# Causal mask of a chunked linear recurrence: from one VectorE multiply per score bank to a ScalarE copy and a GpSimd select in place

## The chip, the cores and the metric

The kernel runs on one core of a Trainium2 chip. The metric is the time of one launch on the device, in microseconds (us), lower is better. All data are fp32. Chunks, batches and experts below are all worked by that one core, one after the other.

## What is computed

Three layers follow one another. The first is a gated linear recurrence over 768 steps for 4 x 8 heads of width 48; the second is a dense mixture of eight experts whose weights come from a Sinkhorn balancing; the third is a top-2 mixture with gathered tokens.

```python
for t in range(S):                       # S = 768, B = 4, H = 8, D = 48
    state = alpha[:, :, t, :, None] * state + np.einsum('bhd,bhe->bhde', k[:, :, t], v[:, :, t])
    y[:, :, t] = np.einsum('bhd,bhde->bhe', q[:, :, t], state)
...
x = _moe_ref(x=y_rows, **moe_kwargs)     # 3072 tokens, 8 experts, all of them for each token
return _moe2_ref(x=x, **moe2_kwargs)     # top 2 of 8 experts
```

The change touches the first layer alone.

## The kernel before

The recurrence is worked in chunks of 128 steps: 6 chunks (`c`) in each of 4 batches (`b`), 24 in all (`i = b * 6 + c`). In a chunk the decay products (`decay`, `inv`) scale queries and keys (`q_dec`, `k_dec`); the scores within the chunk are then one matrix product per head, whose entries with a key later than the query have to be zero, and what comes from earlier chunks is a product with the running `state`. The eight heads lie as 4 groups (`G`) of 2 (`HALVES`, at partitions 0 and 64), so the scores of a chunk fill two PSUM banks of 128 x 512: for each of the 2 halves, 4 groups of 128 x 128, keys on the partitions and queries along a row.

Every engine has a program of its own, written out by hand, and they meet by semaphores only. Batch 0 and batch 3 are unrolled, batches 1 and 2 are a hardware loop. In iteration `c` of a batch each engine does, in this order:

- TensorE (PE; `batch`, L1046): `scores(c+1)`, which is the turning of the decayed keys (`turn_keys`, L1003, waits for `k_dec`) and the 8 score products (L1014); `turn(i-1)` of the finished rows (L986); `keys_values(c+1)` (L1042), which is not there in c = 4; `outputs(c)` (L1029 with the state, L1032 with `probs`), which has no state part in c = 0; `gate(i-1)` (L994). In the last batch, c = 5 has no scores.
- VectorE (DVE; `batch`, L709): `update(c)` of the state (L703, L705; not in c = 5); `mask(c)` (L690): the two score banks are multiplied by the 0/1 matrix `causal` into `probs`; `prepare(c+2)`: two scans (L677, L683), a reciprocal (L680) and two multiplies (L679 `q_dec`, L685 `k_dec`). `prepare(c+2)` waits until `outputs(c-1)` is done.
- ScalarE (ACT; `batch`, L509): `copy_keys(c+1)` (L501), `feed(i-1)` (L487, L488: the turned rows), `single_queries(c+2)` (L506), the rows `y` out of PSUM (L523, waits for `outputs(c)`), `take_logits(i-1)` (L494).
- GpSimd (POOL; `batch`, L375): `total_decay(c+1)` (L366, waits for `k_dec(c+1)`) and `low_part(i-1)` (L372, waits for L488). In the last batch it also splits the first half of the first expert's weights into a high and a low part: `split_hi` (L401) after c = 3, `split_lo` (L407) after c = 4.
- SyncE (SP) loads the chunks, three buffers deep.

The names of the semaphores that matter are `s_dec` (k_dec ready), `s_sc` (scores ready), `s_pr` (probs ready), `s_y` (outputs of a chunk done), `s_spl` (weight parts ready). On TensorE the score products of chunk `i` wait for `s_pr` of chunk `i-2`, and the outputs of chunk `i` for `s_pr` of chunk `i`:

```python
pe.wait_ge(s_pr, i - 1 + PRIMED)      # L1011, scores
...
pe.wait_ge(s_pr, i + 1 + PRIMED)      # L1021, outputs
```

After the last chunk TensorE goes straight on to the dense experts (L1093 up, L1102 down), whose first step waits for `s_spl`.

Of the kernel before, what the change touches and what calls it, by code (L numbers as in the profile page):

```python
# [7 lines left out]
ALU = mybir.AluOpType  # L8
# [5 lines left out]
P = 128  # L14
C = S // P
GP = P + 1
G = H // 2
# [44 lines left out]
def recurrence_and_experts(nc, qka, v, wts, w_route, w_noisy, noise, out):  # L62
# [4 lines left out]
    with ctx:  # L67
# [9 lines left out]

        causal = sb("causal", [P, P])
        ident = sb("ident", [P, P])
# [88 lines left out]
        s_qone = sem("single_queries_copied")  # L168
        s_sc = sem("scores_ready")
        s_pr = sem("probs_ready")  # L170
        s_kt = sem("k_turned")
# [163 lines left out]
        def _(pool):  # L335
            pool.sem_inc(s_spl, PRIMED)
            pool.sem_inc(s_free, 2)
            pool.memset(q_one[:], 0.0)
            pool.sem_inc(s_xs, PRIMED)
            pool.memset(zero[:], 0.0)  # L340
            pool.memset(causal[:], 1.0)
            pool.memset(ident[:], 0.0)
# [8 lines left out]
            pool.wait_ge(s_pool, 1)  # L351

            pool.affine_select(out=causal[:], in_=causal[:], compare_op=ALU.is_ge, fill=0.0,
                               base=0, pattern=[[1, P]], channel_multiplier=-1)

# [13 lines left out]
            def low_part(i, p):  # L369
# [3 lines left out]
                                   x_hi[:, :, bass.ts(i, P)].bitcast(FP32), ALU.subtract).then_inc(s_xs, 1)  # L373

            def batch(b, first, last):  # L375
                for c in range(C):
                    i = b * C + c
                    if c + 1 < C - 1:
                        total_decay(b, c + 1)
                    elif c + 1 == C and not last:  # L380
                        total_decay(b + 1, 0)
                    if not (first and c == 0):
                        low_part(i - 1, (c - 1) % 2)
                    if last and c == C // 2:
                        split_hi(0, 0, 0, True)
                    if last and c == C // 2 + 1:
                        split_lo(0, 0, 0)
# [25 lines left out]

            total_decay(0, 0)
            batch(0, True, False)
            with pool.Fori(1, B - 1) as b:
# [60 lines left out]
        def _(act):  # L477
# [19 lines left out]
            def copy_keys(b, c):  # L497
# [3 lines left out]
                act.activation(k_row[:, c % 2], ps_krow[:], ACT.Copy).then_inc(s_kr, 1)  # L501

            def single_queries(b, c):
                act.wait_ge(s_qd, b * C + c + 1)
# [4 lines left out]
            def batch(b, first, last):  # L509
                for c in range(C):  # L510
# [9 lines left out]
                    elif not last:  # L520
                        single_queries(b + 1, c + 2 - C)
                    act.wait_ge(s_y, i + 1 + PRIMED)
                    act.activation(xrow[:, p], ps_y[:, 0:DM], ACT.Copy).then_inc(s_xr, 1)  # L523
# [6 lines left out]
            copy_keys(0, 0)  # L530
            single_queries(0, 1)
            batch(0, True, False)
            with act.Fori(1, B - 1) as b:
# [118 lines left out]
        def _(dve):  # L652
            for primed in (s_st, s_ac, s_pr, s_gl):
                dve.sem_inc(primed, PRIMED)
# [31 lines left out]

            def mask(i, p):
                dve.wait_ge(s_sc, i + 1)
                for r in range(2):
                    ins = dve.tensor_tensor(probs[:, p, r], ps_scores[p][r][:].rearrange("p (g t) -> p g t", g=G),  # L690
                                            causal[:].unsqueeze(1).to_broadcast([P, G, P]), ALU.mult)
                ins.then_inc(s_pr, 1)

            def update(b, c):
# [14 lines left out]
            def batch(b, first, last):  # L709
                steps.at(b * (PREPARED * C + UPDATED * (C - 2)) + 2 * PREPARED)  # L710
                for c in range(C):
                    i, p = b * C + c, c % 2
                    if c < C - 1:
                        update(b, c)
                    mask(i, p)
                    if c < C - 2:
# [577 lines left out]
```

## Time and profile before

| | |
|---|---|
| three timed runs | 2430.59, 2431.70, 2435.38 us (median 2431.7) |
| profiled execution | its span from first to last instruction is 2430.9 us; no other time of its own is given, and it lies between the first two runs |
| TensorE | busy 2351.5 us, 97% of the span |
| VectorE, ScalarE, GpSimd | busy 45%, 29%, 20% of the span |
| recurrence | TensorE's first matmul at 12.77 us, its first of the dense experts at 180.31 us |

How to read it: over the whole span the kernel is a TensorE kernel. The recurrence is 7% of it, and the shares over the whole say nothing about it; the views of the stretch from 10 to 190 us have to be read by themselves. In the rows of a timeline a run of like instructions is merged, and consecutive matmuls overlap by their pipeline, so that the distance from start to start tells what a group costs.

### The profile page before, as it was taken

To read this page: it belongs to the slowest core of one execution; us is meant where nothing else is said; L and a number is where in the kernel's file an instruction comes from. 1 tells how busy PE (TensorE), PEld (TensorE's weight loads), DVE (VectorE), ACT (ScalarE), POOL (GpSimd) and SP (SyncE) were. 2 spreads that over 40 slices of the span, in tenths; PEclk is the share of its full clock that TensorE was granted. 3 is DMA by queue.
4 is the path that set the end of the run, shared out by engine and by line. 5 is a ranking of instruction groups with operands and counts; after the bars stand their busy time and mean duration, and the time that the engine had idled before them with its cause. 6 is when DMAs were issued, how large, how long until landed. Compare 5 with 4: busy or idle time off the path is not lost.

```text
span 2430.9 us, 41892 instructions
## 1 busy us (share of the span) xinstructions
PE 2351.5 (97%) x14791; PEld 2345.7 (96%) x14791; DVE 1090.8 (45%) x1929; ACT 695.2 (29%) x1247; POOL 486.8 (20%) x307
## 2 busy tenths in 40 slices
PE   7999999999999999999999999999993999999998
PEld 7999999999999999999999999999893999999998
DVE  8982444433333233333323333333453666666664
ACT  3541111111111111111111111111441555555554
POOL 3333202022020120201202102022135232322222
PEclk9999999999999999999999999999995999999999
DMA  6561000000000000000000000000322677777775
GB/s 143 123 184 52 26 0 26 0 26 26 0 26 0 26 26 0 26 0 26 26 0 26 0 26 26 0 26 3 62 30 82 189 228 221 226 214 228 217 229 134
DMA packets 49057, 178.04 MB, mean 73 GB/s; under 512 B 15328, under 2 KB 33760, under 8 KB 39040
## 3 DMA queue, kind: packets, MB, share of 16 engines
q1 hardware_dynamic: 34592, 153.15, 20.4%
q0 software_dynamic: 14432, 24.44, 4.4%
q8 instruction: 21, 0.34, 0.1%
q14 instruction: 12, 0.10, 0.0%
HBM read 154.12 MB, written 23.45 MB: 73 GB/s over the span
## 4 chain that ended last, share of the span: by engine, by line
PE 91%; DVE 5%; issue 2%; DMA 1%; ACT 0%; POOL 0%; another core or an unknown queue 0%; DVEq 0%; ACTq 0%; SPq 0%; POOLq 0%
PE bank L1102 44%; PE bank L1093 43%; PE bank L1014 1%; DVE inv L683 1%; PE bank L1222 1%; DVE decay L677 1%; PE bank L1032 1%; DVE probs L690 1%; PE bank L1161 1%; DMA slots<-record,places 0%; PE bank L1155 0%; ACT xrow L553 0%; PE bank L1029 0%; PE bank L1042 0%; DVE q_dec L679 0%
## 5 line engine op out<-in xcount | busy, mean ns | idle before, releaser
L1102 PE MATMUL bank<-w_hi,h_hi 128*128 128x384 f32 x2032 | 686.4, 338 | 2.9 <-issue 2.9
L1102 PE MATMUL bank<-w_lo,h_hi 128*128 128x384 f32 x2032 | 680.9, 335 | 0.0
L1102 PE MATMUL bank<-w_hi,h_lo 128*128 128x384 f32 x2032 | 680.1, 335 | 0.0
L541 ACT ACTIVATE h_hi<-bank 128x384 fp32r<-128x384 f32 x512 | 251.5, 491 | 1320.7 <-PE bank L1093 1319.6
L1093 PE MATMUL bank<-x_hi,w_hi 128*128 (+1 forms) x1536 | 515.7, 336 | 0.0
L1093 PE MATMUL bank<-x_hi,w_lo 128*128 (+1 forms) x1536 | 514.7, 335 | 0.0
L1093 PE MATMUL bank<-x_lo,w_hi 128*128 (+1 forms) x1536 | 514.7, 335 | 0.0
L759 DVE SCALAR_TENSOR_TENSOR h_lo<-bank,h_hi 128x384 fp32r<-128x384 f32 x512 | 284.7, 558 | 381.4 <-ACT h_hi L541 368.7
L770 DVE SCALAR_TENSOR_TENSOR acc<-bank,route,acc 128x384 f32 (+1 forms) x336 | 186.8, 612 | 574.1 <-PE bank L1102 573.8
L1102 PEld LDWEIGHTS bank<-w_hi,h_hi 128*128 128x128 f32 x2032 | 382.5, 188 | 3.4 <-issue 3.4
L1102 PEld LDWEIGHTS bank<-w_lo,h_hi 128*128 128x128 f32 x2032 | 382.6, 188 | 0.0
L1102 PEld LDWEIGHTS bank<-w_hi,h_lo 128*128 128x128 f32 x2032 | 382.1, 188 | 0.0
L401 POOL TENSOR_TENSOR w_hi<-raw,zero 128x1536 fp32r<-128x1536 f32 x36 | 100.0, 2777 | 1307.1 <-PE bank L1102 1300.4
L1093 PEld LDWEIGHTS bank<-x_hi,w_hi 128*128 128x128 f32 x1536 | 288.3, 188 | 0.1
L1093 PEld LDWEIGHTS bank<-x_hi,w_lo 128*128 128x128 f32 x1536 | 288.3, 188 | 0.0
L1093 PEld LDWEIGHTS bank<-x_lo,w_hi 128*128 128x128 f32 x1536 | 288.3, 188 | 0.0
L940 DVE TENSOR_TENSOR w_lo<-raw,w_hi 128x1536 fp32r<-128x1536 f32 x120 | 208.1, 1755 | 57.0 <-ACT w_hi L611 57.0
L1093 PE MATMUL bank<-xg_hi,w_hi 128*128 128x256 f32 x744 | 210.8, 283 | 1.3 <-DVE xg_lo L947 1.3
L1093 PE MATMUL bank<-xg_hi,w_lo 128*128 128x256 f32 x744 | 210.8, 283 | 0.0
L1093 PE MATMUL bank<-xg_lo,w_hi 128*128 128x256 f32 x744 | 210.8, 283 | 0.0
L611 ACT ACTIVATE w_hi<-raw 128x1536 fp32r<-128x1536 f32 x120 | 175.2, 1485 | 0.0
L958 DVE SCALAR_TENSOR_TENSOR h_lo<-bank,h_hi 128x256 fp32r<-128x256 f32 x248 | 105.4, 425 | 148.0 <-ACT h_hi L628 148.0
(156 smaller groups left out, 1956.3 us busy)
## 6 DMA issues: line engine op xcount, KB each, us to landing
raw<-wts SPq DMA_DIRECT2D x78, 1536.0 KB, 7.1
qka_sb<-qka SPq DMA_DIRECT2D x48, 290.2 KB, 4.9
out_dram<-zrow SPq DMA_DIRECT2D x1, 5376.0 KB, 17.7
v_sb<-v SPq DMA_DIRECT2D x24, 192.0 KB, 2.5
x<-acc SPq DMA_DIRECT2D x8, 576.0 KB
xg<-x,slot_in POOLq DMA_INDIRECT x62, 6.0
out_dram<-ys,slot_out POOLq DMA_INDIRECT x62, 6.8
x<-zrow SPq DMA_DIRECT2D x1, 768.0 KB, 18.5
```

Source lines behind the costliest of these rows:

```text
L401: pool.tensor_tensor(hi[:], raw[:, PARTS[m]], zero[:].to_broadcast([P, (W1C, W2C)[m]]), ALU.add).then_inc(s_pool, 1)
L541: act.activation(h_hi[:, f], ps_h[f][:, 0:TW], ACT.Relu).then_inc(s_hh, 1)
L611: act.activation(split[half][m][0][:], raw2[:, half, PARTS[m]], ACT.Copy).then_inc(s_wh, 1)
L677: steps.link(dve.tensor_tensor_scan(flat(decay[:, n]), flat(qka_sb[:, n, 0]), flat(first_ones[:]), 0.0, ALU.mult, ALU.add))
L683: steps.link(dve.tensor_tensor_scan(flat(inv[:])[:, ::-1], ahead[:, G * GP:0:-1], flat(last_inv[:])[:, ::-1], 0.0, ALU.mult, ALU.add))
L690: ins = dve.tensor_tensor(probs[:, p, r], ps_scores[p][r][:].rearrange("p (g t) -> p g t", g=G), causal[:].unsqueeze(1).to_broadcast([P, G ...
L759: dve.scalar_tensor_tensor(h_lo[:, f], ps_h[f][:, 0:TW], 0.0, h_hi[:, f].bitcast(FP32), ALU.max, ALU.subtract).then_inc(s_hl, 1)
L770: dve.scalar_tensor_tensor(acc[:, t], ps_o[s][:, 0:DM], route[:, t, bass.ds(e, 1)], acc[:, t], ALU.mult, ALU.add).then_inc(s_ac, 1)
L940: dve.tensor_tensor(lo[:], raw2[:, half, PARTS[m]], hi[:].bitcast(FP32), ALU.subtract).then_inc(s_wl, 1)
L958: dve.scalar_tensor_tensor(h_lo[:, f, 0:RW], ps_h[f][:, 0:RW], 0.0, h_hi[:, f, 0:RW].bitcast(FP32), ALU.max, ALU.subtract).then_inc(s_rl, 1)
L1093: mm = pe.matmul(ps_h[f][:, 0:width], w, x, start=(n == 0), stop=(n == len(todo) - 1))
L1102: mm = pe.matmul(ps_o[s][:, 0:DM], hx, w, start=(first and n == 0), stop=(last and n == 2))
```

## The change

ScalarE gets `copy_scores(b, c)`: it waits for the scores of a chunk and copies both banks to `probs` with an activation each. GpSimd gets `mask(b, c)`: it waits for those copies (`s_sw`, new) and runs an `affine_select` in place on each half, which keeps an entry where the query's number is not below the key's and writes 0 elsewhere. VectorE loses its `mask`, and the matrix `causal` goes. ScalarE does `copy_scores(c+1)` in iteration `c`, between `single_queries(c+2)` and the copy of the rows `y`; GpSimd does `mask(c+1)` at the end of iteration `c`.

```diff
+            def mask(b, c):
+                pool.wait_ge(s_sw, b * C + c + 1)
+                pool.sem_inc(s_mark, 1)
+                for r in range(2):
+                    ins = pool.affine_select(out=probs[:, c % 2, r], in_=probs[:, c % 2, r], compare_op=ALU.is_ge,
+                                             fill=0.0, base=0, pattern=[[0, G], [1, P]], channel_multiplier=-1)
+                ins.then_inc(s_pr, 1)
...
                         total_decay(b + 1, 0)
                     if not (first and c == 0):
                         low_part(i - 1, (c - 1) % 2)
+                    if c + 1 < C:
+                        mask(b, c + 1)
+                    elif not last:
+                        mask(b + 1, 0)
                     if last and c == C // 2:
                         split_hi(0, 0, 0, True)
...
+            def copy_scores(b, c):
+                act.wait_ge(s_sc, b * C + c + 1)
+                for r in range(2):
+                    ins = act.activation(probs[:, c % 2, r], ps_scores[c % 2][r][:].rearrange("p (g t) -> p g t", g=G),
+                                         ACT.Copy)
+                ins.then_inc(s_sw, 1)
...
                         single_queries(b + 1, c + 2 - C)
+                    if c + 1 < C:
+                        copy_scores(b, c + 1)
+                    elif not last:
+                        copy_scores(b + 1, 0)
                     act.wait_ge(s_y, i + 1 + PRIMED)
...
-            def mask(i, p):
-                dve.wait_ge(s_sc, i + 1)
-                for r in range(2):
-                    ins = dve.tensor_tensor(probs[:, p, r], ps_scores[p][r][:].rearrange("p (g t) -> p g t", g=G),
-                                            causal[:].unsqueeze(1).to_broadcast([P, G, P]), ALU.mult)
-                ins.then_inc(s_pr, 1)
...
                     if c < C - 1:
                         update(b, c)
-                    mask(i, p)
```

Before the first batch ScalarE also does `copy_scores(0, 0)` and GpSimd `mask(0, 0)`, and `s_pr` is primed by GpSimd.

What stands in a row on GpSimd, in chunks 0 to 3 of batch 0 (`own`, `decay` make `totals`; `x_lo` is `low_part`), before:

```order
L366 TENSOR_TENSOR totals<-own,decay 128x384 x3
L372 TENSOR_TENSOR x_lo<-xT,x_hi 128x3x128
L366 TENSOR_TENSOR totals<-own,decay 128x384
L372 TENSOR_TENSOR x_lo<-xT,x_hi 128x3x128
L366 TENSOR_TENSOR totals<-own,decay 128x384
```

and with the change:

```order
L363 TENSOR_TENSOR totals<-own,decay 128x384
L377 AFFINE_SELECT probs<-probs 128x512 x2
L363 TENSOR_TENSOR totals<-own,decay 128x384
L377 AFFINE_SELECT probs<-probs 128x512 x2
L363 TENSOR_TENSOR totals<-own,decay 128x384
L369 TENSOR_TENSOR x_lo<-xT,x_hi 128x3x128
L377 AFFINE_SELECT probs<-probs 128x512 x2
L363 TENSOR_TENSOR totals<-own,decay 128x384
L369 TENSOR_TENSOR x_lo<-xT,x_hi 128x3x128
L377 AFFINE_SELECT probs<-probs 128x512 x2
```

The two selects of a chunk stand right ahead of the next `totals`, which in program order now waits behind them.

On VectorE in chunks 1 and 2 of batch 0, before:

```order
L703 TENSOR_TENSOR stsum<-state,bank 128x384
L705 TENSOR_TENSOR state<-stsum,totals 128x384
L690 TENSOR_TENSOR probs<-bank,causal 128x512 x2
L677 SCALAR_TENSOR_TENSOR decay<-qka_sb,first_ones 128x516
L679 TENSOR_TENSOR q_dec<-qka_sb,decay 128x512
L680 RECIPROCAL last_inv<-decay 128x4
L683 SCALAR_TENSOR_TENSOR inv<-qka_sb,last_inv 128x516
L685 TENSOR_TENSOR k_dec<-qka_sb,inv 128x512
```

and with the change:

```order
L719 TENSOR_TENSOR stsum<-state,bank 128x384
L721 TENSOR_TENSOR state<-stsum,totals 128x384
L700 SCALAR_TENSOR_TENSOR decay<-qka_sb,first_ones 128x516
L702 TENSOR_TENSOR q_dec<-qka_sb,decay 128x512
L703 RECIPROCAL last_inv<-decay 128x4
L706 SCALAR_TENSOR_TENSOR inv<-qka_sb,last_inv 128x516
L708 TENSOR_TENSOR k_dec<-qka_sb,inv 128x512
```

The two multiplies from PSUM are gone from between the update and the scans; nothing else of VectorE's order changes, and TensorE's does not change at all.

## Rows read from the trace of the kernel before

**Rows 1.** Busy time by stage; then PE clock, DMA share, GB/s.

```profile
20.00:60.00 40.00, 38.83 (x321) 38.62 (x320) 38.83 (x53) 18.05 (x36) 11.34 (x10) 0.91 0.50 111
60.00:100.00 40.00, 39.96 (x363) 39.87 (x362) 38.46 (x51) 20.75 (x43) 12.65 (x11) 1.00 0.53 121
```

**Rows 2.** Timeline of TensorE: where chunks start, start us, us, idle before.

```profile
24.67 0.66 PE L1003 MATMUL bank<-ident,k_dec 128*128 128x128 f32 x4 [0.96 <-DVE k_dec L685]
...
33.08 0.63 PE L1003 MATMUL bank<-ident,k_dec 128*128 128x128 f32 x4
...
52.77 1.10 PE L1003 MATMUL bank<-ident,k_dec 128*128 128x128 f32 x4 [0.20 <-DVE k_dec L685]
...
61.17 0.64 PE L1003 MATMUL bank<-ident,k_dec 128*128 128x128 f32 x4
...
67.03 0.63 PE L1003 MATMUL bank<-ident,k_dec 128*128 128x128 f32 x4
...
70.48 0.39 PE L1029 MATMUL bank<-state,q_dec 128*128 128x96 f32 x2
...
73.77 0.63 PE L1003 MATMUL bank<-ident,k_dec 128*128 128x128 f32 x4
...
126.17 0.65 PE L1003 MATMUL bank<-ident,k_dec 128*128 128x128 f32 x4
...
132.96 0.66 PE L1003 MATMUL bank<-ident,k_dec 128*128 128x128 f32 x4 [0.78 <-DVE k_dec L685]
...
159.25 0.66 PE L1003 MATMUL bank<-ident,k_dec 128*128 128x128 f32 x4
...
168.68 0.96 PE L1003 MATMUL bank<-ident,k_dec 128*128 128x128 f32 x4 [2.51 <-DVE k_dec L685]
...
176.68 0.52 PE L986 MATMUL bank<-ident,xrow 128*128 128x128 f32 x3 [0.36 <-ACT logits L494]
...
180.31 0.42 PE L1093 MATMUL bank<-x_hi,w_hi 128*128 128x384 f32 x1
```

**Rows 3.** Timeline of VectorE: masks a batch apart, and `k_dec` in three chunks.

```profile
103.94 0.69 DVE L685 TENSOR_TENSOR k_dec<-qka_sb,inv 128x512 f32<-128x512 f32 x1
...
105.82 1.28 DVE L690 TENSOR_TENSOR probs<-bank,causal 128x512 f32<-128x512 f32 x2
...
110.36 1.31 DVE L685 TENSOR_TENSOR k_dec<-qka_sb,inv 128x512 f32<-128x512 f32 x1
...
146.26 1.28 DVE L690 TENSOR_TENSOR probs<-bank,causal 128x512 f32<-128x512 f32 x2
...
165.57 3.05 DVE L685 TENSOR_TENSOR k_dec<-qka_sb,inv 128x512 f32<-128x512 f32 x1
```

**Rows 4.** Timeline of GpSimd: a select, and its work of the recurrence.

```profile
6.14 0.29 POOL L356 TENSOR_SCALAR_AFFINE_SELECT below<-ones 128x128 f32<-128x128 f32 x1
...
109.77 1.35 POOL L372 TENSOR_TENSOR x_lo<-xT,x_hi 128x384 f32 x1 [3.17 <-ACT x_hi L488]
111.83 0.83 POOL L366 TENSOR_TENSOR totals<-own,decay 128x384 f32<-128x384 f32 x1 [0.71 <-DVE k_dec L685]
...
164.40 3.67 POOL L401 TENSOR_TENSOR w_hi<-raw,zero 128x1536 fp32r<-128x1536 f32 x1
174.06 0.99 POOL L372 TENSOR_TENSOR x_lo<-xT,x_hi 128x384 fp32r<-128x384 f32 x1 [5.99 <-ACT x_hi L488]
175.01 3.43 POOL L407 TENSOR_TENSOR w_lo<-raw,w_hi 128x1536 fp32r<-128x1536 f32 x1
```

**Rows 5.** Timeline of ScalarE in chunk 1 of batch 2.

```profile
109.61 1.27 ACT L506 ACTIVATE q_one<-q_dec 48x512 f32<-48x512 f32 x2
112.22 0.49 ACT L523 ACTIVATE xrow<-bank 128x384 f32<-128x384 f32 x1 [1.34 <-PE bank L1032]
```

**Rows 6.** Groups by line from 0 to 210 us: busy us, mean ns, idle before.

```profile
L690 DVE TENSOR_TENSOR probs<-bank,causal 128x512 f32<-128x512 f32 x48 | 30.7, 678 | 1.9 <-PE bank L1014 1.9
...
L501 ACT ACTIVATE k_row<-bank 128x512 f32<-128x512 f32 x24 | 14.3, 597 | 16.8 <-PE bank L1003 16.8
```

More of the change, by code:

```diff
@@ L75, in sem @@
             return ctx.enter_context(nc.semaphore(name))
-        causal = sb("causal", [P, P])
         ident = sb("ident", [P, P])
@@ L169, in recurrence_and_experts @@
         s_sc = sem("scores_ready")
+        s_sw = sem("scores_copied")
         s_pr = sem("probs_ready")
@@ L336, in _ @@
             pool.sem_inc(s_spl, PRIMED)
+            pool.sem_inc(s_pr, PRIMED)
             pool.sem_inc(s_free, 2)
@@ L340, in _ @@
             pool.memset(zero[:], 0.0)
-            pool.memset(causal[:], 1.0)
             pool.memset(ident[:], 0.0)
@@ L351, in _ @@
             pool.wait_ge(s_pool, 1)
-            pool.affine_select(out=causal[:], in_=causal[:], compare_op=ALU.is_ge, fill=0.0,
-                               base=0, pattern=[[1, P]], channel_multiplier=-1)
             pool.affine_select(out=below[:], in_=ones[:], compare_op=ALU.is_gt, fill=0.0,
@@ L414, in _ @@
             total_decay(0, 0)
+            mask(0, 0)
             batch(0, True, False)
@@ L531, in _ @@
             single_queries(0, 1)
+            copy_scores(0, 0)
             batch(0, True, False)
@@ L652, in _ @@
         def _(dve):
-            for primed in (s_st, s_ac, s_pr, s_gl):
+            for primed in (s_st, s_ac, s_gl):
                 dve.sem_inc(primed, PRIMED)
@@ L711, in batch @@
                 for c in range(C):
-                    i, p = b * C + c, c % 2
                     if c < C - 1:
                         update(b, c)
-                    mask(i, p)
                     if c < C - 2:
```

## The prediction

> **What bounds the kernel now.** I read the busy shares first. TensorE is busy for 97% of the span, but that is the dense and the gathered experts; the change lies in the recurrence, 168 of 2431 us, so I read that stretch alone. There two engines are full at once: from 60 to 100 us TensorE is busy for 39.96 of 40 us and VectorE for 38.46, while ScalarE has 20.75 and GpSimd 12.65 [rows 1]. Busy shares can't say which of two full engines holds the other, so next comes TensorE's timeline, chunk start by chunk start. It shows a fixed pattern: a full chunk takes 73.77 - 67.03 = 6.74 us, the one whose outputs have no state part (c = 0) 67.03 - 61.17 = 5.86, the one without keys times values (c = 4) 132.96 - 126.17 less its wait of 0.78, that is 6.01 [rows 2]. A batch of six therefore costs TensorE 4 x 6.74 + 5.86 + 6.01 = 38.8 us when nothing holds it. VectorE's own rate is nearly the same: from the mask of one chunk to that of the sixth after it 146.26 - 105.82 = 40.44 us, without a pause in between [rows 3]. TensorE lives on a lead that it loses slowly, and now and then waits for `k_dec`.
>
> So the prize is not the whole of VectorE's time (the masks are 30.7 us [rows 6]) but only what TensorE loses above its pattern. Chunk by chunk [rows 2]: 0.96 us ahead of chunk 1 of batch 0; 0.20 at 52.77, and that chunk then takes 61.17 - 52.77 = 8.40 instead of 6.74, 1.66 more; 0.78 at 132.96; chunk 3 of batch 3 takes 168.68 - 159.25 = 9.43, 2.69 more than 6.74 (2.51 of it the wait for `k_dec`); chunk 4 behind it 176.68 - 168.68 = 8.00, of which 0.36 is a wait for the logits, so 1.63 more than its 6.01. The 1.66 and the 1.63 are no waits: each comes right behind a wait for `k_dec`, with the matmuls themselves slower, and the mean granted clock of the stage that holds the first is 0.91 where the next has 1.00 [rows 1]; some of the time ran at 1.2 instead of 2.4 GHz. The long wait at 168.68 has a cause of its own: VectorE's `k_dec` took 3.05 us there, since GpSimd was splitting weights (3.67 us from 164.40) [rows 3, 4].
>
> **The change, part by part.**
>
> VectorE loses two multiplies a chunk, 1.28 us each pair [rows 3], some 7.7 us a batch: 40.44 becomes 32.8 before anything is added.
>
> ScalarE gains two copies a chunk. The nearest row is `k_row`, also 128 x 512 out of PSUM, 597 ns [rows 6]: 1.2 us a chunk, 29 us in all. They come behind the single queries, and there ScalarE now idles 1.34 us until the outputs are done [rows 5]. They fit that hole; in chunks 0 and 4, which are shorter, they push the copy of the rows `y` by up to 0.9 us, and TensorE needs that one only some 2.3 us into the next chunk. I cost this at nothing. If the cover went, 1.2 us a chunk would be late there.
>
> GpSimd gains two selects of 128 x 512 a chunk. No row has that size. The select of 128 x 128 took 0.29 us [rows 4]; four times that is 1.16, the upper end. From 384 to 1536 elements a two-input operation here grew from 0.99 to 3.43 us, 2.1 ns an element [rows 4]; at half of it for one input the select would take 0.29 + 384 x 1.05 = 0.69, the lower end. I take 0.9, an estimate between. GpSimd then works 0.83 + 1.0 + 1.8 = 3.6 us a chunk of 38.8 / 6 = 6.5 [rows 4]: not full.
>
> What it costs VectorE is the turn-taking. `k_dec` takes 0.69 us alone (103.94) and took 1.31 at 110.36, beside an `x_lo` that takes 0.99 alone: 0.62 us more, the length of `x_lo` less 0.37. `split_hi`, at most 3.67 us long, made it 3.05, 2.36 more [rows 3, 4]. The multiply out of PSUM never showed such a stretch (mean 678 ns in 48 [rows 6]), and that is the one that leaves. If a select costs VectorE 0.9 - 0.37 = 0.53, all twelve of a batch add 6.4: 32.8 + 6.4 = 39.2 at most, and 37.3 if seven in ten meet. TensorE's 38.8 is then the bound, or within 0.4 us a batch of it. The Trainium skill (SBUF — State Buffer, "Who interferes with whom") speaks against the change here: a VectorE instruction with two SBUF inputs and a GpSimd instruction that reads SBUF exclude each other, and the later one blocks until the first ends. By that rule, taken to the letter, the sum would have the whole 0.9 for each select that VectorE meets, and the trace agrees with it in kind, not in size: 0.62 us for an `x_lo` of 0.99. What a charge of the whole length comes to is worked out below, from rows, as the second rival.
>
> The mask becomes late instead of early. The copies end about 0.5 us before the next chunk starts (ScalarE's row copy at 112.22, the chunk at 126.17 - 2 x 6.74 = 112.69 [rows 2, 5]), the selects 1.8 later, or 3.0 later where a scan and a multiply go between. Outputs begin 70.48 - 67.03 = 3.45 us into a chunk [rows 2], so 0.9 us are left; in chunk 4, without keys times values, they begin 0.7 earlier, and I charge 0.15 a batch, 0.6 in all. The score products wait for the mask of two chunks before, which is long done. `totals` on GpSimd is queued behind the selects, some 2 to 3 us into the chunk; its update needs keys times values too, at 3.5. SyncE's loads wait for `k_dec` and only come earlier. Dropping `causal` takes its fill and select from GpSimd's start (0.29 us the select [rows 4]), hidden behind the first load.
>
> The last batch is a place of its own. `split_hi` now comes after the selects, so some 8 us into chunk 3, when `k_dec` of chunk 5 (ready about 5 us into it) is past: the 2.51 us wait and its slow clock go. But GpSimd then has in a row: select to 8.0, `split_hi` 2.8, `x_lo` 1.0, selects 1.8, `split_lo` 3.43 [rows 4], with small waits to 17.15 us after the start of chunk 3. TensorE's outputs of chunk 5, which now have no scores ahead of them, want the last mask at 13.4 and get it at 13.75, and the dense experts want `split_lo` at about 16.6 and get it at 17.15: 0.55 us lost, 0.35 of it already at the outputs.
>
> At the start VectorE is 1.2 us earlier with `k_dec` of chunk 2, but the first selects and `totals` fall on its scans (0.5 + 0.45): 0.3 of the 0.96 us are won.
>
> **The sum.** Won: 0.20 + 1.66 + 0.78 + 2.69 + 1.63 + 0.3 = 7.26. Lost: 0.6 + 0.55 = 1.15. Net 6.1 us. The profiled span of 2430.9 would be 2424.8; the median of the three runs lies 0.8 above that span, so 2431.7 - 6.1 = **2425.6 us**, 0.25% less. A measurement of this kernel can tell about 0.2% from no change, 4.9 us, so the forecast is barely outside it.
>
> **Rivals.**
>
> *Nothing to see (2428.9).* The half-clock stretches do not go with the waits: 0.78 us of wait at 132.96 had none behind it [rows 2], 0.20 had. If both come back elsewhere, as the new short waits at the masks allow, 1.66 + 1.63 are not won, and 2.8 us are left. Against it: each of them followed a wait for `k_dec`, and these become rare.
>
> *The two engines take strict turns (2439).* If each select costs VectorE its whole 0.9, twelve add 10.8: 43.6 us a batch. From chunk 1 of batch 0 to the end of chunk 3 of batch 3 are 21 chunks, today 168.68 - 24.67 = 144.0 us; at 43.6 / 6 they take 152.6, 8.6 more; with 0.55 lost at the end and 1.63 saved there, 2431.7 + 7.5 = 2439.2. The same comes of a select of 1.27 us at the 0.37 off. The point from which it decides is today's mean of 6.86 us a chunk, 41.1 a batch: (41.1 - 32.8) / 12 = 0.69 us a select. For it: VectorE starts its scans just when the selects start, so nearly all will meet. Against it: `x_lo` costs only 0.62 of 0.99, and VectorE has time to wait once the masks are gone.
>
> *The mask itself is what TensorE waits for.* If the selects take 1.16 us and let a scan and a multiply go first each time, the mask is ready 3.1 us into the chunk, still ahead of 3.45; only the fours and the end of the last batch lose, 0.5 x 4 + 0.5 x 2 more by estimate, giving 2425.6 + 3 = 2428.6.
>
> **How the numbers follow.** The forecast's case gets 0.48. It runs from a gain of 5 us to one with nothing lost and all of the start won: 7.26 + 0.66 more of the first wait + the slow chunk behind it (33.08 - 24.67 = 8.41, 1.67 above 6.74 [rows 2]) = 9.6, or 2422.1. Nothing to see gets 0.28 and the late mask 0.06, both within 0.2%; strict turns or a dearer select 0.18. The range takes the first three whole and a part of the last, some 0.88 in all less what I may have overlooked: 2421.5 to 2438. Faster by over 0.2%: 0.48; within: 0.34; slower: 0.18.
>
> **What would show it.** Right: TensorE's chunk starts 6.74 us apart from chunk 2 of batch 0 to chunk 3 of batch 3, no wait of over 0.3 us for `k_dec`, no 3 us `k_dec`; VectorE with pauses, waiting for TensorE's outputs; selects of about 0.9 us; dense experts beginning near 174 instead of 180.31 us, and the time after that unchanged. Wrong: selects of over 1.1 us with scans of 1.8 us and more beside them and `k_dec` late in every chunk (strict turns); outputs (L1032) that wait for GpSimd's select in full chunks (mask late); or slow stretches of TensorE with no wait ahead of them.

## The result

Faster by 0.6%, little but clear of the noise: 2417.38 us median (2415.69 to 2419.67, four runs) against 2431.14 (2429.89 to 2435.38) on the same chip, ratio 0.9943 with a 95% interval of 0.9931 to 0.9955. That is 13.8 us less, where 6.1 were forecast (2425.6, range 2421.5 to 2438): the sign is right, the size is outside the range. The profiled execution has a span of 2417.9 us, 13.0 less than the 2430.9 of before.

First the two stages of [rows 1], now with the change (sum of busy time and count for each engine, then granted clock, DMA share, GB/s):

```profile
20.00:60.00 40.00, 39.16 (x354) 39.03 (x354) 38.18 (x42) 26.38 (x53) 23.96 (x24) 1.00 0.58 130
60.00:100.00 40.00, 40.00 (x364) 40.00 (x363) 38.16 (x41) 27.70 (x56) 27.21 (x24) 1.00 0.54 122
```

TensorE is full and its clock is 1.00 in both. VectorE is busy for 38.2 us of 40 although its masks are gone. That is 37.0 us in the 38.8 that a batch takes on TensorE; the forecast had 37.3 to 39.2. GpSimd went from 12.65 to 27.2 and ScalarE from 20.75 to 27.7. TensorE's timeline, for [rows 2]:

```profile
12.82 1.09 PE L1017 MATMUL bank<-ident,k_dec 128*128 128x128 f32 x4 [12.82 <-DVE k_dec L708]
...
23.31 0.66 PE L1017 MATMUL bank<-ident,k_dec 128*128 128x128 f32 x4 [0.84 <-DVE k_dec L708]
...
30.08 0.63 PE L1017 MATMUL bank<-ident,k_dec 128*128 128x128 f32 x4
...
153.00 0.63 PE L1017 MATMUL bank<-ident,k_dec 128*128 128x128 f32 x4
...
159.74 0.63 PE L1017 MATMUL bank<-ident,k_dec 128*128 128x128 f32 x4
...
166.10 0.77 PE L1000 MATMUL bank<-ident,xrow 128*128 128x128 f32 x3 [0.36 <-ACT logits L505]
166.66 0.58 PE L1043 MATMUL bank<-state,q_dec 128*128 128x96 f32 x2
...
172.92 0.67 PE L1107 MATMUL bank<-x_hi,w_hi 128*128 128x384 f32 x1
...
176.44 0.43 PE L1107 MATMUL bank<-x_hi,w_hi 128*128 128x384 f32 x1
...
185.00 0.41 PE L1116 MATMUL bank<-w_hi,h_hi 128*128 128x384 f32 x1 [2.80 <-issue]
```

After 23.31 no chunk waits for `k_dec`; the pattern of 6.74 and 5.86 us holds to 159.74. But the last chunk takes 172.92 - 166.10 = 6.82 us where before it took 180.31 - 176.68 = 3.63 [rows 2]: behind the 0.36 us wait for the logits the matmuls run at 1.2 GHz, and do so until 176.4. The same wait stood in before, and the clock stayed up. The order and sizes of GpSimd's work in the last batch, for [rows 4]:

```profile
159.22 1.54 POOL L377 TENSOR_SCALAR_AFFINE_SELECT probs<-probs 128x512 f32<-128x512 f32 x2 [0.80 <-ACT probs L517]
160.74 2.74 POOL L411 TENSOR_TENSOR w_hi<-raw,zero 128x1536 fp32r<-128x1536 f32 x1
163.48 1.00 POOL L369 TENSOR_TENSOR x_lo<-xT,x_hi 128x384 fp32r<-128x384 f32 x1
164.55 1.22 POOL L377 TENSOR_SCALAR_AFFINE_SELECT probs<-probs 128x512 f32<-128x512 f32 x2
165.74 3.43 POOL L417 TENSOR_TENSOR w_lo<-raw,w_hi 128x1536 fp32r<-128x1536 f32 x1
```

Two selects that meet nobody take 1.22 us together, 0.63 each with a small overlap: less than my lower bound of 0.69. With VectorE at work a pair takes up to 2.44, and the mean of one over all 48 is 0.87. `split_hi` meets no `k_dec` now, and `split_lo` is done at 169.2, well ahead of 172.9.

**Where 13.0 us went.** The difference of the two timelines, from chunk to chunk, is 1.36 us at 23.31; 1.64 for the chunk behind it, slow in before; 0.29 and 1.63 at 49.49 and behind; 0.19; 0.94 at 126.90; 0.19; 2.69; 1.64; and -3.19 in the last chunk: 7.4 by the start of the dense experts. The half clock after it takes 1.6 more, so the first down matmul is 190.79 - 185.00 = 5.8 us earlier. From there to the first `take_rows` of the routed steps both kernels take 1510.9 us. The other 7.2 us lie at one spot 1550 us later. ScalarE in the third routed step, before:

```profile
1733.67 1.17 ACT L553 ACTIVATE xrow<-acc 128x1152 f32 x1
...
1739.65 0.49 ACT L541 ACTIVATE h_hi<-bank 128x384 fp32r<-128x384 f32 x1 [1.10 <-PE bank L1093]
1745.43 0.49 ACT L560 ACTIVATE xT<-bank 128x384 f32<-128x384 f32 x1 [5.29 <-remote]
...
1757.42 1.17 ACT L553 ACTIVATE xrow<-acc 128x1152 f32 x1 [0.17 <-issue]
```

and after:

```profile
1727.89 1.17 ACT L576 ACTIVATE xrow<-acc 128x1152 f32 x1
...
1733.89 0.49 ACT L564 ACTIVATE h_hi<-bank 128x384 fp32r<-128x384 f32 x1 [1.10 <-PE bank L1107]
1734.84 0.49 ACT L583 ACTIVATE xT<-bank 128x384 f32<-128x384 f32 x1 [0.46 <-PE bank L1169]
...
1744.46 1.17 ACT L576 ACTIVATE xrow<-acc 128x1152 f32 x1 [0.17 <-issue]
```

The step takes 1757.42 - 1733.67 = 23.75 us before and 16.57 after, while the four behind it take 16.4 to 16.6 in both. In before, ScalarE stood still for 5.29 us ahead of its third `take_turned`, and the profile names no engine for it ("remote"), though TensorE's turn was done by 1740.6. The chain of waits of before has it too (start, us, what):

```profile
1739.75 5.66 another core or an unknown queue
1745.43 0.50 ACT xT L560
```

TensorE then waited 3.82 us for it and ran at half clock behind:

```profile
1745.97 1.47 PE L1161 MATMUL bank<-wn,xT 128*128 128x16 f32 x6 [3.82 <-ACT xT L560]
1747.28 0.67 PE L1102 MATMUL bank<-w_hi,h_hi 128*128 128x384 f32 x1
```

No instruction of the change lies there. So two questions went to the chip: what made the gain in the recurrence, and why before has this stall.

### The profile page after: what moved, and what is told of

It is laid out like the page before. It is cut to its first block, busy times and chain, and to the rows that moved or that the text cites. A ratio compares the mean times of both kernels' runs of the same rounds, so it can differ in the third digit from the quotient of the medians.

```text
span 2417.9 us, 41960 instructions
## 1 busy us (share of the span) xinstructions
PE 2346.0 (97%) x14791; PEld 2341.0 (97%) x14791; DVE 1076.9 (45%) x1881; ACT 720.0 (30%) x1295; POOL 538.4 (22%) x353
## 4 chain that ended last, share of the span: by engine, by line
PE 95%; DVE 2%; DMA 1%; issue 1%; ACT 0%; POOL 0%; DVEq 0%; ACTq 0%; SPq 0%; POOLq 0%
PE bank L1116 44%; PE bank L1107 43%; PE bank L1028 2%; PE bank L1046 2%; PE bank L1236 1%; PE bank L1043 1%; PE bank L1056 1%; PE bank L1008 1%; PE bank L1017 1%; PE bank L1175 0%; DMA slots<-record,places 0%; PE bank L1169 0%; PE bank L1000 0%; ACT xrow L576 0%; DVE acc L784 0%
```

## The experiments

The kernels of each group ran on one chip, beside the kernel before. e1 to e8 carry the same chip number, the later groups others. Before had medians of 2423.9 (e1 to e4), 2422.9 (e5 to e8), 2424.3 (e9 to e12), 2422.9 (one run, e13 to e16) and 2427.7 us (e17, e18). "Step" is the time of the third routed step, "dense" the start of the dense experts, "down" the first down matmul.

### e1 to e4: ScalarE's place, and the split alone

e1 (36 instructions more), e2 (10) and e3 (the changed kernel, 220 more in three places) differ by lines like this one:

```
+            for _ in range(36):
+                act.sem_inc(s_amark, 1)
             act.wait_ge(s_masks, 1)
```

> The kernel before with 36 semaphore increments that nobody waits for at the head of ScalarE's program, where it idles until 10.5 us; nothing else changes. Theory A (ScalarE's code address decides): in the kernel before ScalarE stalls 5.3 us at L560 near 1740 us, in a loop whose code lies on instructions 238 to 269 of its program, across the 256th; the changed kernel has 36 instructions more ahead of it and no stall. With 36 put ahead here the loop lies on 274 to 305, the stall goes and 7.2 us with it: some 2424 us, while TensorE's first dense matmul stays at 180 us. Rival B (the stall comes from the timing of the recurrence or of DMAs): the stall stays, 2431 us.

> The same with 10 increments instead of 36. Theory A: the loop lies on 248 to 279, still across the 256th instruction, so a stall of about 5 us stays, at another instruction of the loop: 2431 us. Rival C (any shift of ScalarE's code will do): 2424 us.

> The changed kernel with 220 increments in ScalarE's program (110 at its head, 50 and 60 in the dense part), so that the same loop lies on instructions 494 to 525, across the 512th. Theory A: a stall of some 5 us comes back near 1734 us, with 3 us at half clock or so behind it: 7 us more than the changed kernel, 2424 us. Rival B: 2417 us, no stall.

e4 is the kernel before with `split_hi` one chunk later:

```
-                    if last and c == C // 2:
+                    if last and c == C // 2 + 1:
                         split_hi(0, 0, 0, True)
-                    if last and c == C // 2 + 1:
                         split_lo(0, 0, 0)
```

> The kernel before, with GpSimd's split_hi of the first weights moved from behind chunk 3 of batch 3 to behind chunk 4, next to split_lo: one part of what the change does to the order. Theory (the 2.5 us wait for k_dec at 168.7 is the collision with split_hi): k_dec of chunk 5 takes under 1.4 us, the wait and the slow stretch behind it go, 2.5 to 4 us won, less some 0.5 of waiting for split_lo: 2428 us. Rival (VectorE is that late by itself): the wait of over 1.5 us stays, 2431 us or more.

e1: 2422.1 us, ratio 0.9993 (0.9983 to 1.0003), no stall, step 16.56. e2: 2426.0, ratio 1.0003 (0.9994 to 1.0013), a stall of 3.60, step 20.51. e3: 2416.1, ratio 0.9962 (0.9947 to 0.9976), no stall though the loop lay across the 512th instruction. So e1 and e2 went theory A's way (e2's stall is at the same instruction, where A had named another), e3 did not. A stall of 3.6 us costs 3.9 here, one of 5.3 cost 7.2 on the first chip.

e4: 2427.8, ratio 1.0010 (0.9996 to 1.0023). The 2.51 us wait for `k_dec` went (chunks start at 154.49, 161.24 and 167.98), yet dense began at 181.2 against 178.1 and 178.3 in e2 and e1. The last chunk took 6.9 us at half clock, as in the changed kernel, and two chunks that began with a short wait took 8.4 us, as the one at 52.77 in [rows 2]:

```profile
92.31 0.95 PE L1002 MATMUL bank<-ident,k_dec 128*128 128x128 f32 x4 [0.38 <-DVE k_dec L684]
133.52 1.12 PE L1002 MATMUL bank<-ident,k_dec 128*128 128x128 f32 x4 [0.71 <-DVE k_dec L684]
```

The move of the split need not be what took the wait away, though. e2 has the split where it was and has no such wait either, and its `k_dec` takes 1.30 us:

```profile
165.05 1.30 DVE L687 TENSOR_TENSOR k_dec<-qka_sb,inv 128x512 f32<-128x512 f32 x1
```

Both have the two slow chunks and no wait for `k_dec` behind the second; the 2.51 us wait stands in the profiles without these two (before, e1, e9 to e11). Against e2, e4 has dense 3.1 us later, which is its half clock in the last chunk. So e4 does not separate the split from VectorE's pace, and what the move alone is worth in an execution like that of before is not shown. That its median of 2427.8 fell on the expected 2428 is chance: before has 2423.9 on this chip.

### e5 to e8: what the selects cost, and the clock at the end

e5 is the changed kernel again. e6 adds two spare selects per chunk; e7 takes all selects out, so its scores are never masked; e8 adds four spare transposes. Each is the changed kernel with the edit shown:

```
+                for r in range(2):
+                    pool.affine_select(out=spare[:, c % 2, r], in_=ones[:, 0:120].unsqueeze(1).to_broadcast([P, G, 120]),
+                                       compare_op=ALU.is_ge, fill=0.0, base=0, pattern=[[0, G], [1, 120]],
+                                       channel_multiplier=-1)
```
```
-                for r in range(2):
-                    ins = pool.affine_select(out=probs[:, c % 2, r], in_=probs[:, c % 2, r], compare_op=ALU.is_ge,
-                                             fill=0.0, base=0, pattern=[[0, G], [1, P]], channel_multiplier=-1)
-                ins.then_inc(s_pr, 1)
+                pool.sem_inc(s_pr, 1)
```
```
+                    if last and c == C - 2:
+                        pe.wait_ge(s_kr, B * C + PRIMED)
+                        for g in range(4):
+                            pe.transpose(ps_krow[:, g * P:(g + 1) * P], k_dec[:, c % NB, g], ident[:])
```

> The changed kernel as it is, a second time. Theory (two gains: some 5.8 us in the recurrence; and the loss of one ScalarE stall in the third routed step, which cost 7.2 us in the first profile of the kernel before and 3.9 us on the second chip): 10 to 14 us under the kernel before if this chip has a stall of the first size, 9 to 10 us if of the second; dense experts begin at 171.8 to 173, no stall of ScalarE at the third routed step. Rival (the 7.2 us were a chance of the two profiles, not of the kernels): the profile shows the stall here too, and the difference of the times is 6 us.

> The changed kernel with two spare selects (128 x 480, bf16 out) ahead of each chunk's own pair on GpSimd, so that GpSimd has some 1.2 us more of work per chunk under the same turn-taking with VectorE. Theory (GpSimd and VectorE take turns, VectorE is busy 38.2 of 40 us per batch and so has 1.8 us left): VectorE's busy time goes up by 4 to 8 us per batch, it becomes the bound, chunk starts move apart, and the dense experts begin 25 to 60 us later than in the changed kernel. Rival (selects only fill gaps that VectorE leaves): VectorE's durations stay at their means (decay scan 1.56 us, k_dec 0.87 us) and the dense experts begin within 2 us of the changed kernel's.

> The changed kernel without its selects: the scores' non-causal part is not zeroed, GpSimd only passes the signal on. It says what the selects cost. Theory (TensorE is the bound through all the chunks, 40.0 of 40 us): chunk starts stay within 0.3 us of the changed kernel's and the dense experts begin at the same time or at most 1 us earlier; VectorE's busy time per 40 us falls from 38.2 by 3 to 6 us. Rival (selects still hold TensorE back at the y matmuls): dense experts begin 2 to 3 us earlier, the sum of the waits on y.

> The changed kernel with four spare transposes on TensorE (128 x 128 each, into a bank that nobody reads) behind the last batch's fifth chunk, where TensorE stood idle for 0.36 us for the logits and then ran at half clock from 166 to 176. Theory (the idle moment let the clock fall): no half-clock stretch there, the last chunk takes 3.6 instead of 6.8 us, the first down matmul comes 2 to 4 us earlier than in the changed kernel on this chip, less 0.5 us for the spare work. Rival (the clock falls for another reason, or as on the second chip not at this place): the stretch stays or moves to another place, and the time is the same within 1 us.

| | median us | ratio, interval | dense | down |
|---|---|---|---|---|
| e5 changed | 2414.8 | 0.9958, 0.9941 to 0.9974 | 173.2 | 185.1 |
| e6 spare selects | 2443.6 | 1.0082, 1.0062 to 1.0101 | 195.1 | 207.3 |
| e7 no selects | 2413.9 | 0.9956, 0.9939 to 0.9972 | 169.8 | 180.4 |
| e8 spare transposes | 2414.5 | 0.9961, 0.9947 to 0.9975 | 169.6 | 180.1 |

e5 has no stall and lies 8.1 us under before, between the 6 of the rival and the 9 to 14 of the theory. Its four times are 2414.1, 2414.6, 2414.9 and 2419.2, and the last is the profiled one. Its timeline has the half clock in the last chunk, e7's does not behind the same wait:

```profile
166.24 0.87 PE L1000 MATMUL bank<-ident,xrow 128*128 128x128 f32 x3 [0.36 <-ACT logits L505]
166.90 0.58 PE L1043 MATMUL bank<-state,q_dec 128*128 128x96 f32 x2
167.28 0.98 PE L1046 MATMUL bank<-v_sb,probs 128*128 128x48 f32 x4
```

is e5, and e7 is

```profile
166.22 0.52 PE L997 MATMUL bank<-ident,xrow 128*128 128x128 f32 x3 [0.36 <-ACT logits L502]
166.58 0.36 PE L1040 MATMUL bank<-state,q_dec 128*128 128x96 f32 x2
166.78 0.57 PE L1043 MATMUL bank<-v_sb,probs 128*128 128x48 f32 x4
```

So the fall of the clock behind 0.36 us of idle time is a matter of the single execution, worth 3.4 us at dense (173.2 against 169.8). At down the distance is 4.7. e3, e13, e14 and e15, which have the selects, have the same wait and no fall. With the hole filled (e8) there was none:

```profile
165.44 0.63 PE L1079 MATMUL bank<-ident,k_dec 128*128 128x128 f32 x4
165.94 0.52 PE L1000 MATMUL bank<-ident,xrow 128*128 128x128 f32 x3
166.30 0.36 PE L1043 MATMUL bank<-state,q_dec 128*128 128x96 f32 x2
```

e8's five times lie between 2414.2 and 2416.7, none near 2419. The median hardly moves (2414.5 against 2414.8). The hole is filled in e12 and e18 too, again with no fall; but of the sixteen profiles that have the hole (e6, where a second wait follows at once, left out) only three have the fall: after, e4 and e5. So three profiles without the hole do not show that filling it prevents the fall.

e7 against the changed kernel tells what the selects cost. Its stage from 60 to 100 us:

```profile
60.00:100.00 40.00, 40.00 (x365) 40.00 (x363) 32.63 (x42) 27.72 (x57) 15.06 (x12) 1.00 0.54 122
```

VectorE is busy for 32.6 us instead of 38.2, so the selects, 12.4 in that time, cost it 5.5 us, 0.45 each on balance, and TensorE does not notice: 40.00 of 40 in both, the same pattern, dense at 169.8 against e8's 169.6. The groups of the changed kernel show where the turns are taken, mean ns of one:

```profile
L377 POOL TENSOR_SCALAR_AFFINE_SELECT probs<-probs 128x512 f32<-128x512 f32 x12 | 10.4, 888 | 4.2 <-ACT probs L517 4.2
L706 DVE TENSOR_TENSOR_SCAN inv<-qka_sb,last_inv 128x516 f32<-128x516 f32 x7 | 10.1, 1446 | 0.2
L700 DVE TENSOR_TENSOR_SCAN decay<-qka_sb,first_ones 128x516 f32<-128x516 f32 x6 | 9.5, 1580 | 1.0 <-PE bank L1046 0.9 <-DMA qka_sb<-qka 0.2
L708 DVE TENSOR_TENSOR k_dec<-qka_sb,inv 128x512 f32<-128x512 f32 x7 | 9.4, 1337 | 0.2
L702 DVE TENSOR_TENSOR q_dec<-qka_sb,decay 128x512 f32<-128x512 f32 x6 | 4.9, 815 | 0.2
```

Both scans take 1233 ns in e7; beside selects they take 1580 and 1446, and the selects 888 where they need 630. The selects also shift GpSimd's other work: `k_dec` takes 1337 where e7 has 693, mostly beside an `x_lo`, and `q_dec` 815 where e7 has 1066. So the 0.45 is what having a select costs VectorE in sum, not the length of one collision. The price was again less than the whole length of a select, and GpSimd paid part of it. The Trainium skill (SBUF — State Buffer, "Who interferes with whom") has a VectorE instruction with two SBUF inputs contend with a GpSimd instruction that reads SBUF, by an exclusive lock; these rows agree in kind.

e6 doubles the number of selects, and the limit is not where I had expected it. From 60 to 100 us:

```profile
60.00:100.00 40.00, 37.66 (x320) 36.93 (x319) 31.09 (x36) 24.71 (x51) 36.69 (x32) 0.96 0.46 103
```

and its groups:

```profile
L378 POOL TENSOR_SCALAR_AFFINE_SELECT spare<-ones 128x480 bf16<-128x480 f32 x12 | 13.3, 1132 | 3.2 <-ACT probs L522 3.2
L382 POOL TENSOR_SCALAR_AFFINE_SELECT probs<-probs 128x512 f32<-128x512 f32 x10 | 13.0, 1317 | 0.0
...
L705 DVE TENSOR_TENSOR_SCAN decay<-qka_sb,first_ones 128x516 f32<-128x516 f32 x6 | 8.6, 1432 | 5.1 <-PE bank L1051 5.1
```

GpSimd is nearly full (36.7 of 40), VectorE falls to 31.1 where I had expected it to rise, and TensorE waits for the mask (`outputs` for L382, up to 1.9 us a time). Dense is 22 us later, a little below the 25 to 60 that I expected, by way of GpSimd and the mask rather than VectorE. This is the third rival of the prediction, reached at twice the work; the changed kernel has 12.8 us of 40 to spare on GpSimd.

### e9 to e12: the stall again, and a better version

> The kernel before as it is, one more profile. Question: is the stall of ScalarE in its third routed step a property of this kernel (theory A) or of single executions (theory B, chance)? A: the stall is there, 3 to 6 us, at the third take_turned of that step, and that step takes 20 to 24 instead of 16.6 us. B: about as likely absent as present.

> The kernel before with 36 counting instructions at the head of ScalarE's program, one more profile. Theory A (where ScalarE's routed loop lies in its program decides; with 36 more it lies at instructions 274 to 305, as in the changed kernel): no stall, as in the first profile of it. Theory B: as likely with a stall as without.

> The kernel before with 20 counting instructions at the head of ScalarE's program: its routed loop then lies at 258 to 289, just behind its 256th instruction instead of across it (238 to 269 without, 248 to 279 with ten). Theory A (the loop crossing the 256th instruction makes the stall): no stall. If another position decides, or the profiled execution, the stall can be here.

e9: 2423.1 us, no stall, step 16.60, dense 178.5, down 189.0. e10: 2425.2, none. e11: 2422.7, a stall of 2.03 us, step 17.42, although the loop lay behind the 256th instruction. Theory A has fallen: the same kernel has a stall in one profile and none in another, and a loop behind the boundary has one too. These are single executions; e10's is 2425.2 without a stall, since it began the routed steps 3 us later than e9. The Trainium skill (Runtime: NRT & Kernel Launch, "Instruction fetch mechanics": programs come in blocks of 256 instructions, and a taken branch that leaves the two blocks at hand forces a fetch) had suggested it; these runs do not bear it out for this stall.

e12 is e8 with two more edits, one on GpSimd and one on TensorE:

```
-            low_part(B * C - 1, (C - 1) % 2)
             split_part(0, 0, 1, True)
+            low_part(B * C - 1, (C - 1) % 2)
...
             dense_step(0, 0, 0, False)
+            pe.wait_ge(s_xs, B * C + PRIMED)
             dense_unit(0, 0, False, 1)
```

> The changed kernel with the four spare transposes and with the first expert's second weight matrix split on GpSimd ahead of the low part of the last token tile, which TensorE first needs eight steps later (it then waits for that one by name). In the changed kernel TensorE stood idle 2.8 us before its first down matmul, for that split, and then ran 3.1 us at half clock. Expected: the split ends 1.5 to 4 us earlier, the first down matmul comes 2 to 3.5 us earlier than with the spare transposes alone (180.1 there), the half-clock stretch after it goes or shrinks, and the time is 2 to 5 us under theirs (2414.5). Rival (the slack is needed elsewhere, the x_lo or the next split comes late): no gain.

2412.1 us (2411.2 to 2414.0), ratio 0.9948 (0.9930 to 0.9966). The 2.8 us hole ahead of the first down matmul is gone, and so is the half clock behind it:

```profile
179.38 0.34 PE L1111 MATMUL bank<-x_hi,w_lo 128*128 128x384 f32 x1
179.56 0.34 PE L1120 MATMUL bank<-w_hi,h_hi 128*128 128x384 f32 x1
179.73 0.33 PE L1120 MATMUL bank<-w_lo,h_hi 128*128 128x384 f32 x1
```

From dense to down it takes 7.5 us where e8 takes 10.5. This profile reached dense 2.5 us behind e8's, with a slow chunk at 24.18, so its down is only 0.5 us ahead of e8's, less than the 2 to 3.5 expected; e18's, below, is 2.6 ahead. The hole is no work of the change: it stands in before too, 2.86 us long, and the half clock behind it came in some profiles only (e5, e7, e8 among others, not in before or after).

### e13 to e18: whose transfers, whose place

Instructions come in by DMA, and the DMA view shows when; that of before from 1733 to 1750 us has this one:

```profile
q14 instruction: 1, 0.01, 0.1%
```

Counted from the third step's `take_rows` (to some 0.1 us), the profiles of before and of its edits show one 8 KB transfer at 7.5 to 8.5 us (9.96 in the first, which had the longest stall). The changed kernel, e3, e5, e8 and e12 show two, at 0.0 to 0.3 and at 10.2. The change shortened VectorE's program by 39 instructions ahead of that place and lengthened GpSimd's by 54. e13 to e15 are one kernel, the changed one with VectorE's 39 put back; e16 is before with GpSimd's 54 put in:

```
+            for _ in range(39):
+                dve.sem_inc(s_vmark, 1)
```
```
+            for _ in range(54):
+                pool.sem_inc(s_mark, 1)
```

> The changed kernel with 39 counting instructions at the head of VectorE's program, so that its routed loop lies at the same numbers as in the kernel before. Theory V (an instruction transfer of VectorE, which in the kernel before falls beside ScalarE's third take_turned, makes the stall): the 8 KB instruction transfer moves from 10.2 to 7.5 to 8.5 us into the third routed step, and the stall of 2 to 5 us appears in about half of the three profiles. Theory G (GpSimd's place, or its selects): transfer at 10.2, no stall. Theory B (chance that has nothing to do with the edits): stall about as likely as in before, wherever the transfer is.

> The same kernel as e13, a second profile; the theories expect the same.

> The same kernel as e13, a third profile; the theories expect the same.

> The kernel before with 54 counting instructions at the head of GpSimd's program, so that its routed part lies at the same numbers as in the changed kernel. Theory V: the 8 KB instruction transfer at 7.5 to 8.5 us into the third routed step stays, another comes at 0.0 to 0.3; a stall in half of such profiles. Theory G: no transfer at 7.5, no stall.

> The kernel of e16 timed. If GpSimd's place keeps the stall away and the stall comes in half the executions of the kernel before (3.9 us each): median 1.5 to 3 us under before, hardly an execution over 2425. If chance alone decides: the same median within 1 us and the same spread (2420 to 2428).

> The kernel of e12 timed again: 2411 to 2413 us, 9 to 13 us under before, ratio 0.9945 to 0.9960.

The transfers moved as named: with VectorE's place put back the later one comes at 7.7, 8.5 and 8.4 us instead of 10.2, the one at 0.0 stays; with GpSimd's place moved, one appears at 0.0 and the one at 7.8 stays. So the later one is VectorE's and the earlier GpSimd's. The stall did not come with VectorE's: none in e13 to e15 (2419.8, 2419.6 and 2420.7 us; the 39 instructions put their first chunk at 16.6 to 16.9 us instead of 12.8). If it came in four of seven, as in before and its edits, three profiles without it would be chance once in thirteen, so this speaks against theory V and does not settle it. Theory G had no transfer at 7.5 us in e16, and it is there. All profiles together:

| 8 KB transfers in the third step | profiles | with a stall (us) |
|---|---|---|
| VectorE's at 7.5 to 10.0, none at 0 | before, e1, e2, e4, e9, e10, e11 | 4: before 5.29, e2 3.60, e4 3.58, e11 2.03 |
| GpSimd's at 0.0 to 0.3, VectorE's at 7.7 to 8.8 | e13 to e17 | 0 |
| GpSimd's at 0.0 to 0.3, VectorE's at 10.2 | after, e3, e5, e8, e12, e18 | 0 |
| VectorE's at 10.2, none at 0 | e6, e7 | 0 |

Four of seven against none of thirteen: if four stalls fell at random on twenty profiles, all would be in those seven once in 140 times. But the groups were drawn with the first profiles known. Taken by kernel alone, before and its edits have four in nine, the changed kernel and its edits none in eleven, which chance gives once in 38. Which part of the change keeps the stall away is not shown. ScalarE's place does not decide (e1 and e10 have none, e11 has one). e16 and e17 differ from before in GpSimd's place alone and have none, but two profiles without a stall would be chance once in five. e17's times lean the same way: 2425.4 us against 2427.7, ratio 0.9989 (0.9977 to 1.0000), one of eleven times over 2428 against seven of fifteen of before. But seven of the eleven are over 2425, where I had expected hardly one; the interval touches 1, and other things spread these times too. So GpSimd's place is a lead, no more, and how it could hold up ScalarE no view shows.

e18: 2412.2 us (2411.2 to 2413.0), ratio 0.9934 (0.9920 to 0.9948), dense 170.0, down 177.4. The time is the expected one; the distance to before, 15.5 us, is more than the 9 to 13 expected, because before was slower on this chip. It is the fastest version: 2.3 us under e8 and 5 under the changed kernel's median on the first chip, though these are times of different chips.

## Why the prediction was wrong

The step that failed is a term that the sum puts at nothing: the rest of the launch behind the recurrence, "the time after that unchanged". The stage of the change was forecast to be 6.1 us shorter and was, in the two profiles, 7.4 shorter at dense and 5.8 at down. The remaining 7.2 us are a stall of ScalarE in the profile of before, 1550 us later, 5.66 us of the chain of waits and named "another core or an unknown queue". I read the recurrence alone and took the rest of the span as a constant. This is shown for the two profiled executions. The other launches on that chip (2429.9 to 2435.4 us before, 2415.7 to 2417.4 changed) left no profile, so whether they differ by such stalls is not known, and why ScalarE stalls is open. On the chip of e1 to e8 the medians differ by 7.8 (e3) and 8.1 us (e5), inside the gain of 5 to 9.6 us that the forecast's own case allows.

How much of this is the stage depends on one slow chunk. Seven other profiles of before and its edits (without e4, whose last chunk ran at half clock) have dense at 178.0 to 178.9, whether their chunk at 24 us was slow (e1, e2, e9, e10) or not (e11, e16, e17). The changed kernel has 169.6 to 170.0 without a slow chunk (e7, e8, e18) and 171.8 and 172.1 with one (e3, e12). e1 and e3, both with it:

```profile
178.26 0.42 PE L1095 MATMUL bank<-x_hi,w_hi 128*128 128x384 f32 x1
...
171.82 0.42 PE L1113 MATMUL bank<-x_hi,w_hi 128*128 128x384 f32 x1
```

So the stage is 6.4 us shorter (e1 against e3, e9 against e12) where both have the slow chunk, and 8.1 to 8.9 us shorter where the changed kernel has none (e17 against e18, e9 against e8). The forecast of 6.1 was near the first, with terms that were off in both directions. That it came near is partly luck.

By the prediction's own steps:

- **The baseline.** The forecast added 0.8 us because the median lay that far above the profiled span. But in every later run the launch time lies 1.7 to 2.1 us above the span of the same execution, so the profiled execution of before took some 2432.8 us, more than the median. Every prize of the sum was read from that one long execution.
- **VectorE's pace** was near. Without selects 31.6 us a batch (e7's 32.63 of 40; forecast 32.8), with them 37.0, TensorE the bound with its pattern of 38.8. In the two profiles the waits at 52.77 and 132.96, the `k_dec` of 3 us and the slow chunks all went: 0.29 + 1.63 + 0.94 + 2.69 + 1.64 measured for 0.20 + 1.66 + 0.78 + 2.69 + 1.63. The 1.66 was a chance of that execution of before: none of the eight other profiles of before and its edits has a slow chunk there.
- **The select's price** was too high: 0.63 us alone for 0.9, below both my bounds. Its charge to VectorE was 0.45, near the 0.53 taken, since the charge was not length less 0.37 (0.26) either. The two errors met, by luck.
- **The start** was undersized: 1.36 us for 0.3, and the slow chunk behind it, 1.64, which stood only in the range's bound, was won too. This term hangs on the execution: there is a slow chunk at 24 us in e10, without the change, and in e3 and e12, with it.
- **The late mask** cost nothing: no wait of `outputs` in the whole of the changed recurrence, where 0.6 was charged. `split_lo` was in time as well, where 0.55 was charged.
- **The end** cost what I had not counted: -3.2 us, the half clock behind 0.36 us of idle time that I had listed as harmless. I had argued that slow stretches follow waits for `k_dec`; this one followed a wait for the logits, as in three of the sixteen profiles that have that wait.
- Strict turns did not come: the select's charge stayed under the 0.69 from which that rival decides. "Nothing to see" fell in the middle of the recurrence, where no slow stretch came back, and had its point at the end.

## What to carry to other kernels

Before a sum is made against one profiled execution, read its whole chain of waits for entries that no engine explains, and repeat the profile: here 5.3 us of stall, worth 7.2, stood in the profiled execution of the baseline, far from the moved work. The 13.8 us of the first chip would have been taken for the gain of moving the masks, of which the other chips and the stage show 6.4 to 8.9. Moving work off a full engine is priced at its destination in turns, not in busy time; take it out altogether (e7) and double it (e6) to see whether the bound notices and which engine fills first. Compare profiles with the same slow chunks: e4 seemed to remove a wait that e2, without its edit, did not have either. A hole of a third of a microsecond can be followed by half clock; whether filling it pays is not shown here.

## What was not expected of the hardware

- Idle time of 0.36 us on TensorE was followed by 10 us at 1.2 GHz in the profiles of the changed kernel, e4 and e5, and by none in thirteen others, before and e7 among them. The same instructions, the same wait, 3.2 to 3.4 us apart.
- A select of 128 x 512 on GpSimd took 0.63 us, one of 128 x 128 0.29: 0.34 us for 384 elements a row more. The two-input subtraction of [rows 4] grows by (3.43 - 0.99) / 3 = 0.81 for as many.
- Instruction transfers moved with 39 instructions added to VectorE's program or 54 to GpSimd's, each its own one and not the other's; 10 to 220 more in ScalarE's (e1 to e3) left them where they were. ScalarE stalled for 2.0 to 5.3 us at the same instruction in four of nine profiles of before and its edits, in none of eleven of the changed kernel and its edits. Why is open.
